# Spreading the half contractions of a fused attention and two-layer kernel between the products of a group

### What does this kernel compute?

```python
qn = q / (np.linalg.norm(q, axis=1, keepdims=True) + 1e-06)
kn = k / (np.linalg.norm(k, axis=1, keepdims=True) + 1e-06)
s = kn.transpose(0, 2, 1) @ qn / tau
s = s - s.max(-1, keepdims=True)
a = np.exp(s); a /= a.sum(-1, keepdims=True) + 1e-09
x = (v @ a).reshape(6016, 256)
h = x @ moe_w_in
x = (h * np.clip(h + 3.0, 0.0, 6.0) / 6.0) @ moe_w_out
h = np.maximum(x @ moe2_w_in, 0.0)
out = (h * h) @ moe2_w_out
```

### Which lines change?

```diff
                 elif G > 1:
                     contract(C11, 0, G - 1)
-                    contract(C11, 1, G - 1)
                 if G > 0:
                     pe.wait_ge(p5_ready, G)
                 first_weights(4)
...
                 product(bank_e, S1, T1, G, True).then_inc(p5_made, 1)
                 if G == 1:
                     contract(C11, 0, G - 1)
+                if G > 0:
                     contract(C11, 1, G - 1)
                 inputs(T2)
                 pe.wait_ge(seed_ready, G + 1)
                 product(bank_b, S2, T2, G, False).then_inc(u2_made, 1)
+                if G > 0:
+                    contract(C21, 0, G - 1)
                 inputs(B21)
                 product(bank_a, A12, B21, G, False).then_inc(hid_made[C11], 1)
                 if G > 0:
-                    contract(C21, 0, G - 1)
+                    contract(C21, 1, G - 1)
                 else:
                     fold_high(QUARTERS - 1, 0)
...
                 product(bank_b, S3, T3, G, False).then_inc(u3_made, 1)
                 if G > 0:
-                    contract(C21, 1, G - 1)
+                    contract(C12, 0, G - 1)
                 else:
                     fold_high(QUARTERS - 1, 1)
                 inputs(B22)
                 product(bank_c, S4, B22, G, False).then_inc(hid_made[C12], 1)
+                if G > 0:
+                    contract(C12, 1, G - 1)
                 inputs(T4)
                 pe.wait_ge(h22_ready, G + 1)
                 product(bank_b, A22, T4, G, False).then_inc(hid_made[C21], 1)
                 if G > 0:
-                    contract(C12, 0, G - 1)
-                    contract(C12, 1, G - 1)
                     contract(C22, 0, G - 1)
                     contract(C22, 1, G - 1)
```

### What did one profiled run look like?

How to read it: one execution, slowest core, us unless ns; L and a number is a source line. 1 busy time by engine, 2 the same in 40 slices (tenths; PEclk the granted TensorE clock), 3 DMA queues, 4 the chain that set the end, 5 groups by cost and what they waited for, 6 DMA issues and landing times.

```text
span 1032.9 us, 13585 instructions
## 1 busy us (share of the span) xinstructions
PE 1022.5 (99%) x4626; PEld 860.3 (83%) x4626; DVE 777.6 (75%) x1206; ACT 661.1 (64%) x1128; POOL 140.4 (14%) x158
## 2 busy tenths in 40 slices
PE   8999999999999999999999999999999999999997
PEld 7978888888888888888998888888888888888996
DVE  6798877777867877877867787777787777677665
ACT  7786766666656665666666665665665665665653
POOL 4667400000000000100166610000000000000000
PEclk9999999999999999999999999999999999999999
DMA  9911102000101101111012201021002003100101
GB/s 344 281 59 42 42 21 57 5 21 27 36 1 41 37 0 42 30 42 41 1 41 83 87 1 42 1 59 24 1 13 69 1 1 83 35 1 1 42 1 37
DMA packets 71718, 46.24 MB, mean 45 GB/s; under 512 B 51424, under 2 KB 60896, under 8 KB 71648
## 3 DMA queue, kind: packets, MB, share of 16 engines
q1 hardware_dynamic: 69360, 44.25, 14.5%
q10 hardware_dynamic: 2288, 1.11, 0.4%
HBM read 33.03 MB, written 12.32 MB: 44 GB/s over the span
## 4 chain that ended last, share of the span: by engine, by line
PE 93%; SPq 3%; DVE 2%; DMA 1%; ACT 1%; issue 0%; POOL 0%; DVEq 0%
PE acc L618 17%; PE acc L619 17%; PE acc L622 17%; PE bank_bc L595 8%; PE bank_bc L596 8%; PE bank_bc L597 8%; PE bank_a L596 4%; PE bank_a L597 4%; PE bank_a L595 4%; PE bank_e L597 2%; PE bank_e L595 2%; PE bank_e L596 2%; SPq L311 1%; DMA w_in_raw<-w_in_dram 1%; SPq L313 1%
## 5 line engine op out<-in xcount | busy, mean ns | idle before, releaser
L1113 DVE TENSOR_TENSOR gated_lo<-gated,gated_hi 128x512 fp32r<-128x512 f32 (+1 forms) x384 | 272.2, 710 | 110.5 <-ACT gated_hi L850 110.1
L618 PE MATMUL acc<-gated_hi,wo_lo 128*128 128x512 f32 (+1 forms) x768 | 296.2, 386 | 0.4 <-DVE wr L1064 0.3
L622 PE MATMUL acc<-gated_lo,wo_hi 128*128 128x512 f32 (+1 forms) x768 | 295.9, 385 | 0.0
L619 PE MATMUL acc<-gated_hi,wo_hi 128*128 128x512 f32 (+1 forms) x768 | 295.7, 385 | 0.0
L850 ACT ACTIVATE gated_hi<-gated 128x512 fp32r<-128x512 f32 (+1 forms) x384 | 235.5, 614 | 3.5 <-DVE gated L1107 2.5
L618 PEld LDWEIGHTS acc<-gated_hi,wo_lo 128*128 128x128 f32 x768 | 144.2, 188 | 28.6 <-DVE wr L1064 0.8
L622 PEld LDWEIGHTS acc<-gated_lo,wo_hi 128*128 128x128 f32 x768 | 144.2, 188 | 27.3 <-DVE gated_lo L1113 0.4
L619 PEld LDWEIGHTS acc<-gated_hi,wo_hi 128*128 128x128 f32 x768 | 144.2, 188 | 26.5
L595 PE MATMUL bank_bc<-xs_hi,wi_hi 128*128 128x512 f32 (+1 forms) x384 | 148.7, 387 | 1.0 <-DVE bank_bc L1125 0.8
L597 PE MATMUL bank_bc<-xs_hi,wi_lo 128*128 128x512 f32 (+1 forms) x384 | 148.0, 385 | 0.0
L596 PE MATMUL bank_bc<-xs_lo,wi_hi 128*128 128x512 f32 (+1 forms) x384 | 147.9, 385 | 0.0
(11 more groups left out here) (135 smaller groups left out, 1330.9 us busy)
## 6 DMA issues: line engine op xcount, KB each, us to landing
qk<-q_dram SPq DMA_DIRECT2D x23, 256.0 KB, 7.4
qk<-k_dram SPq DMA_DIRECT2D x21, 256.0 KB, 9.6
v_raw<-v_dram SPq DMA_DIRECT2D x40, 128.0 KB, 3.2
y_dram<-y_sb SPq DMA_DIRECT2D x10, 512.0 KB, 2.6
xr<-y_dram SPq DMA_DIRECT2D x10, 512.0 KB, 5.0
out_dram<-out_sb SPq DMA_DIRECT2D x40, 128.0 KB, 2.6
w_in_raw<-w_in_dram SPq DMA_DIRECT2D x4, 512.0 KB, 8.2
w_out_raw<-w_out_dram SPq DMA_DIRECT2D x1, 2048.0 KB, 8.5
```

What stands on the lines that cost most here:

```text
L618: nc.tensor.matmul(to, wo_lo[:, f, cols], gated_hi[:, tile, 0:n], start=(upper and g == 0), stop=False)
L619: nc.tensor.matmul(to, wo_hi[:, f, cols], gated_hi[:, tile, 0:n], start=False, stop=False)
L622: mm = nc.tensor.matmul(to, wo_hi[:, f, cols], gated_lo[:, tile, 0:n], start=False, stop=(not upper and g == GROUPS - 1))
L1113: nc.vector.tensor_tensor(gated_lo[:, tile, 0:n], gated[:, tile, 0:n], gated_hi[:, tile, 0:n].bitcast(F32), ALU.subtract) \
```

### How fast was the old version?

| what | before |
|---|---|
| median of 3 runs | 1034.22 us (1033.76 to 1034.22) |
| profiled execution, its own time | 1034.73 us |
| profiled execution, span | 1032.9 us |
| TensorE matmuls busy | 1022.5 us (99%), 4626 matmuls |
| VectorE busy | 777.6 us (75%) |
| ScalarE busy | 661.1 us (64%) |
| granted TensorE clock | 1.00 of full speed |
| TensorE's share of the chain that ended last | 93% |

### What happened to the run time?

New time over old: 1.0034, so close to no change.

The changed kernel takes 1037.62 us (median of 7 runs, 1037.01 to 1037.98) against 1034.06 us before (7 runs beside them, 1033.37 to 1034.60). The ratio is 1.0034, with a 95% interval of 1.0025 to 1.0044. The change makes the kernel slower by about 3.5 us.

The account below looks back on a forecast made before the run. The prediction took TensorE, busy 99% of the span, to bound the kernel. Borders 0.6 us plus end 0.6 us minus cover 0.3 us made 0.9 us on 1034.2 us: 1035.1 us, range 1033.4 to 1037.0 us.

Parts of the forecast that it names:

- the same: Whole kernel: time within 0.2% of before, with 1035.1 us expected; chance 0.83.
- c21's nearer place does no harm: Steady group: c21's first half comes one place earlier, its split still ends about a microsecond ahead, so no wait.
- S3 and A22 gain cover: S3 and A22 get nine matmuls of cover in place of six: worth at most 1.0 us, expected 0.3 us.
- the 1.0 us that the prediction held to be all there was: TensorE's largest idle group, before the products into bank_bc: 1.0 us in 384 matmuls, the most that cover could win.
- six borders: First layer's step borders: c12's first half waits for ScalarE's accumulator copy, 0.1 us at each of six, 0.6 us.
- the rounding of its 0.03 us to 0.1 us: At a border: copy ends about 6.15 us into the group, against 6.12 us for c12's new place; counted as 0.1 us.
- the end loses 0.6 us: Very end: S4 and its chain through c21's ramp to the last contractions come one place later, 0.6 us more.
- only idle time can be won: TensorE, busy 99% of the span: no matmul removed or added, so only idle time, nearly gone, can be won.
- The strongest way to be slower that the prediction named: Most groups: c21's split misses its nearer place by 0.05 us, 96 times, 4.8 us, giving 1039.0 us; slower had chance 0.13.

### Why was the prediction wrong?

The kernel became slower by 3.5 us, 0.34%, where 0.9 us and "the same" were forecast; 1037.62 us also lies above the upper end of the range, 1037.0 us. The main cause: c21 and c12 now come to TensorE before what they wait for is done, at nine or ten places out of 95 groups, and the last contractions wait longer, since S4, on which they hang, comes one place later. (A place is three matmuls, 0.68 us.) Everywhere else the new order costs nothing: with the order of before in 20 groups, those of the loss and the ones around them, and the changed order in the other 75, the kernel took 1034.21 us, a ratio of 1.0000 (0.9991 to 1.0009) to the kernel before. The distances between matmul starts in the two traces hold 3.30 us of the loss.

- **That c21's nearer place does no harm, because its split ends about a microsecond ahead: this is the step that failed.** It was read from a steady group and used for all. The waits at c21, and at A12 right behind it, were put at nothing and came to 2.5 us: 0.68 us more in group 1, where c21's first half has to wait for a piece of the second weight matrix that GpSimd is still splitting (0.93 us in place of 0.25 us), and 1.8 us more in the groups in which VectorE is late, above all 3, 5 and 53 (0.67 us for VectorE's split of c21 in group 53 alone).
- **That S3 and A22 gain cover, nine matmuls in place of six, worth 0.3 us: true at these two products, wrong in the sum.** Their own waits in those late groups fell from 2.1 us to 0.6 us. That is more than the 1.0 us that the prediction held to be all there was, because the idle time in the profile leaves out what the matmul ahead covers. But VectorE makes the split of c21 ahead of S3's seed, in one queue, and c21 now stands ahead of S3 and takes up the wait. Together these groups lose 2.56 us in place of 2.25 us. In group 53 the queue begins with A22 of the group before and takes 7.6 to 7.8 us; there were 11 places to S3, 7.7 us, and the change leaves 10, 7.0 us, so the loss rose from 0.37 to 0.98 us. In group 5 it begins with S4, one product earlier, and takes 9.0 us; from there both orders have 12 places, 8.4 us, and the loss stayed at 0.78 us.
- **That six borders (where a step of eight groups ends) lose 0.1 us each, since ScalarE's copy of the accumulator ends just behind c12's new place: the mechanism was right, the size was not.** They lose 0.24 to 0.33 us each, 1.64 us more than before, nearly half of the loss and 1.04 us more than the forecast 0.6 us. The copy ended where it was put, at four borders 0.02 us behind c12's place; but the matmul started only 0.14 us after the end of the copy, and the one behind it was 0.08 us late too. For these two the prediction had only the rounding of its 0.03 us to 0.1 us. With ScalarE's copy put ahead of c11's ramp, and nothing else changed, the six waits vanished and the kernel took 1035.7 us in place of 1037.62 us.
- **That the end loses 0.6 us, since S4 and the chain behind it come one place later: right.** The last contractions lose 1.06 us in place of 0.39 us, and 0.39 to 0.46 us wherever the last group kept the order of before.
- **That only idle time can be won: right.** Steady groups take 10.2 us in both orders.
- **The strongest way to be slower that the prediction named**, c21 missing its place by 0.05 us in most groups, did not happen: no steady group lost anything. The loss was in the exceptions, which the argument from one steady group could not see.

The four pieces (0.68 for group 1, 1.64 for the borders, 0.31 for the late groups, 0.67 for the end) make 3.30 us of the 3.47 us between the traces. The first and the last were not run alone as experiments of their own; they came and went with the order of their group in the traces of all the kernels that mix the two orders (0.93 us or 0.24 to 0.26 us, 1.06 us or 0.39 to 0.46 us).

### What carries over to other kernels?

When the engine that bounds a kernel is already dense, a new order can only make waits, and they come in the exceptional iterations: the first, the last, those behind a border, and those in which a helper engine is slow. Read one of each kind, not the steady one. Cover is to be counted from where the slower engine's queue begins, not from the last thing that it waits for: work moved in front of a product is taken from behind it, and what is moved may itself wait on that queue. And where matmuls are shown overlapping, a short wait stands in no list of waits; it is found in the distances between starts.

### What was not expected of the hardware?

**VectorE's subtractions are longer while GpSimd works.** Two groups of VectorE's instructions in the changed kernel, from 85 to 150 us, where GpSimd is busy for a good part, and from 300 to 365 us, where it does nothing (count | busy us, mean ns):

```profile
L1115 DVE TENSOR_TENSOR gated_lo<-gated,gated_hi 128x512 fp32r<-128x512 f32 x24 | 19.8, 830 | 2.7 <-ACT gated_hi L852 2.6
L1105 DVE SCALAR_TENSOR_TENSOR gated<-gated,bank_bc 128x512 f32<-128x512 f32 x13 | 8.9, 682 | 1.4 <-ACT gated L844 1.4
```

```profile
L1115 DVE TENSOR_TENSOR gated_lo<-gated,gated_hi 128x512 fp32r<-128x512 f32 x24 | 16.5, 688 | 3.9 <-ACT gated_hi L852 3.9
L1105 DVE SCALAR_TENSOR_TENSOR gated<-gated,bank_bc 128x512 f32<-128x512 f32 x13 | 8.9, 685 | 2.8 <-ACT gated L844 2.8
```

The split, with both inputs in SBUF, takes 830 ns in place of 688 ns; the gate, with one input in PSUM, takes 682 and 685 ns. Over the whole changed kernel, the 33 splits of 512 tokens that overlap an instruction of GpSimd take 991 ns on the mean, up to 1507 ns, and the other 287 take 688 ns. Groups 3, 5 and 53 lie where GpSimd works beside the groups (85 to 116 us and 590 to 600 us); that the long splits are what makes VectorE late there is likely, but no run tested it. The Trainium skill, in "SBUF — State Buffer", section "SBUF: two separate sides", says that VectorE and GpSimd share one pair of SBUF ports as an exclusive lock, which a VectorE operation with two SBUF inputs has to take against a GpSimd operation that reads SBUF. By that rule the split should suffer, since GpSimd's instructions in the first stretch read tiles in SBUF, and the gate should not. The trace agrees as to which of the two suffers: 142 ns more on the mean for the split, nothing for the gate.

**Tiles of 448 run in one of two rhythms.** In the kernel with eleven of the 95 groups in the changed order and the others in that of before, the first matmuls of groups 42 and 43, in the timeline:

```profile
486.19 0.37 PE L595 MATMUL bank_a<-xs_hi,wi_hi 128*128 128x448 f32 x1
...
495.49 0.37 PE L595 MATMUL bank_a<-xs_hi,wi_hi 128*128 128x448 f32 x1
```

These 45 matmuls take 9.30 us, 206.7 ns each, without a wait and at a granted clock of 1.00. In the kernels before and after the same groups take 9.12 us, 202.7 ns each. The slower rhythm began behind a border's wait in group 41 and lasted until the tiles of 512 came back in group 48. In the changed kernel group 41 waits at the same place, 0.33 us in all, and the faster rhythm followed. What decides between the two was not tried.
